# Routed attention and two projections in one kernel: probabilities computed once and turned by TensorE

## The diff under test

The scores of a head are computed once, by query tile. ScalarE takes the exponential straight from them with the row maximum as bias, and its accumulator gives the row sums. TensorE turns the probabilities in float32, 36 blocks of 128x128 per head in nine units of four (one PSUM bank each, three banks in turn). ScalarE copies the `hi` part of a unit from PSUM, VectorE subtracts it from the unit for the `lo` part. v's two parts lie side by side as one stationary operand, so two passes (`hi`, `lo`) give the high and low halves of the output in different partitions; DMAs bring them together and GpSimd adds them. The one-hot rows are made in another way: all six tiles are turned at once, a matmul with `first` marks the first of equal maxima, and the rows go to their place through DRAM. The scale is put into the queries, and GpSimd splits q, k, v, x and the first weights. Operand sets fall from three to two.

```diff
@@ -24,12 +24,18 @@
 LOW1 = 32
-ROW_OH = ROW_M = D + LOW1
+ROW_OH = D + LOW1
 K_OH = ROW_OH + CLUSTERS
-K_ROWS = ROW_M
-K_COLS = ROW_M + 2
-SETS = 3
-HALF = NT // 2 * P
+K_LOW = D + LOW1
+SETS = 2
+HALF_TILES = NT // 2
+HALF = HALF_TILES * P
+UNIT = 4
+UNITS = NT * NT // UNIT
+PT_BANKS = 3
+OH = NT * CLUSTERS
...
-            def move_sums(n):
-                row = D if n % 2 == 0 else 0
-                sp.wait_ge(o_copied, n + 1)
+            def onehots_out(n):
+                sp.wait_ge(q_rows_ready, n + 1)
+                sp.wait_ge(k_rows_ready, n + 1)
                 if n:
-                    sp.wait_ge(sums_in, 16 * n)
-                sp.dma_start(sums_dram.unsqueeze(0), o_sb[row:row + 1, o_slot(n)]).then_inc(sums_out, 16)
-            def spread_sums(n):
-                sp.wait_ge(sums_out, 16 * (n + 1))
-                if n:
-                    sp.wait_ge(inv_ready, n)
-                sp.dma_start(sums[:, :], sums_dram.rearrange("(p j) -> p j", j=NT)).then_inc(sums_in, 16)
+                    sp.wait_ge(parts_moved[(n - 1) % 2], 16 * PART_DMAS * ((n - 1) // 2 + 1))
+                sp.dma_start(oh_dram, oh_rows[0:OH, :, :].bitcast(f32)).then_inc(oh_out, 16)
+            def place_onehots(n):
+                b, p = n % SETS, n % 2
+                sp.wait_ge(oh_out, 16 * (n + 1))
+                if n >= SETS:
+                    sp.wait_ge(scores, NT * (n - SETS + 1))
+                for r, dst in enumerate((qa, ka)):
+                    sp.dma_start(dst[ROW_OH:K_OH, b].bitcast(f32).rearrange("c (j t) -> c j t", t=P),
+                                 oh_dram.rearrange("(j c) r t -> r c j t", c=CLUSTERS)[r]).then_inc(parts_moved[p], 16)
...
-            def move_odd(r):
-                sp.wait_ge(o_copied, 2 * r + 2)
-                sp.wait_ge(sums_out, 16 * (2 * r + 1))
-                sp.dma_start(o_sb[D:P, o_slot(2 * r)], o_sb[D:P, 1]).then_inc(o_moved, 16)
+                sp.dma_start(inv_all[rows].rearrange("p c j -> p (c j)"), inv_dram.unsqueeze(0).to_broadcast([D, S])).then_inc(inv_in, 16)
+            def move_output(n):
+                r = n // 2
+                sp.wait_ge(o_copied, 2 * (n + 1))
+                if n % 2 == 0:
+                    if r:
+                        sp.wait_ge(x_sum_ready, r)
+                    sp.dma_start(o_low[0:D, :], o_sb[D:P, o_slot(n)]).then_inc(low_moved, 16)
+                else:
+                    sp.dma_start(o_low[D:P, :], o_sb[0:D, 1]).then_inc(odd_moved, 16)
+                    sp.wait_ge(low_moved, 16 * (r + 1))
+                    sp.dma_start(o_sb[D:P, o_slot(2 * r)], o_sb[D:P, 1]).then_inc(odd_moved, 16)
...
+            def v_split(n):
                 p = n % 2
+                pool.wait_ge(v_in[p], 16 * (n // 2 + 1))
+                if n >= 2:
+                    pool.wait_ge(pv, 2 * (n - 1))
+                pool.tensor_copy(v_cat[:, p, :, p], v_raw[:, p]).then_inc(v_hi_ready, 1)
                 pool.wait_ge(v_hi_ready, n + 1)
-                pool.tensor_tensor(v_low[:, p, :, p], v_raw[:, p], v_one[:, p, :, p].bitcast(f32),
+                pool.tensor_tensor(v_cat[:, p, :, 1 - p], v_raw[:, p], v_cat[:, p, :, p].bitcast(f32),
                                    ALU.subtract).then_inc(v_lo_ready, 1)
+            def qk_scale(n):
+                pool.wait_ge(qk_in[n % 2], 16 * (n // 2 + 1))
+                pool.tensor_scalar(qk_raw[:, n % 2], qk_raw[:, n % 2], row_scale[:, 0:1], None, ALU.mult).then_inc(qk_scaled, 1)
+            def qk_high(n):
+                pool.wait_ge(qk_scaled, n - 1)
+                pool.wait_ge(parts_moved[n % 2], 16 * PART_DMAS * (n // 2))
+                pool.tensor_copy(qk_hi[:, n % 2], qk_raw[:, n % 2]).then_inc(qk_hi_ready[n % 2], 1)
+            def qk_low(n):
+                pool.wait_ge(qk_hi_ready[n % 2], n // 2 + 1)
+                pool.tensor_tensor(qk_lo[:, n % 2], qk_raw[:, n % 2], qk_hi[:, n % 2].bitcast(f32),
+                                   ALU.subtract).then_inc(qk_lo_ready[n % 2], 1)
+            def x_sum(r):
+                pool.wait_ge(low_moved, 16 * (r + 1))
+                pool.wait_ge(odd_moved, 32 * (r + 1))
+                pool.tensor_tensor(o_sb[:, o_slot(2 * r)], o_sb[:, o_slot(2 * r)], o_low[:, :], ALU.add).then_inc(x_sum_ready, 1)
...
-            def exps(n, i):
-                g = NT * n + i
-                act.wait_ge(scores_t, g + 1)
-                if g >= 3:
-                    act.wait_ge(p_lo_ready, g - 2)
-                act.activation(probs[:, g % 3], st_ps[:, 0:S], ACT.Exp, scale=SCALE).then_inc(exp_ready, 1)
-            def high(n, i):
-                g = NT * n + i
-                act.wait_ge(exp_ready, g + 1)
-                if g >= 3:
-                    act.wait_ge(pv, g - 2)
-                act.activation(p_hi[:, g % 3], probs[:, g % 3], ACT.Copy).then_inc(p_hi_ready, 1)
...
+            def tops_copy(n):
+                act.wait_ge(tops_tr, n + 1)
+                if n:
+                    act.wait_ge(oh_found, n)
+                act.activation(tops_t[0:OH, :], turned_ps(n), ACT.Copy).then_inc(tops_copied, 1)
+            def q_rows(n):
+                act.wait_ge(k_rows_ready, n + 1)
+                if n:
+                    act.wait_ge(oh_out, 16 * n)
+                act.activation(oh_rows[0:OH, 0], turned_ps(n)[:, 0:P], ACT.Relu, scale=MASK).then_inc(q_rows_ready, 1)
+            def exps(g, extra=None):
+                n, j = g // NT, g % NT
+                act.wait_ge(max_ready, g + 1)
+                if extra is not None:
+                    extra()
+                if g >= 2:
+                    act.wait_ge(pt_tr, UNITS * ((g - 2) // NT) + last_unit((g - 2) % NT) + 1)
+                act.activation(probs[g % 2][:, :], s_ps[g % 2][:, 0:S], ACT.Exp, bias=neg_max[:, n % 2, j:j + 1],
+                               accum_out=row_sum[:, n % 2, j:j + 1]).then_inc(exp_ready, 1)
+            def high(n, u):
+                g = UNITS * n + u
+                act.wait_ge(pt_tr, g + 1)
+                if n:
+                    act.wait_ge(pv, 2 * n - (1 if (UNIT * u + UNIT - 1) // NT < HALF_TILES else 0))
+                act.activation(blocks(p_hi, u), pt_ps[g % PT_BANKS][:, :], ACT.Copy).then_inc(p_hi_ready, 1)
+            def o_copy(n, h):
                 p = n % 2
-                act.wait_ge(pv, NT * (n + 1))
+                act.wait_ge(pv, 2 * n + h + 1)
                 if p == 0 and n >= 4:
                     act.wait_ge(x_lo_ready, n // 2 - 1)
                 if p and n >= 2:
-                    act.wait_ge(sums_out, 16 * (n - 1))
-                    act.wait_ge(o_moved, 16 * (n // 2))
-                act.activation(o_sb[:, o_slot(n)], o_ps[:, 0:S], ACT.Identity, bias=sum_bias[:, p:p + 1]).then_inc(o_copied, 1)
...
+            for n in range(2):
+                tops_copy(n)
+                q_rows(n)
+            exps(0)
+            for n in range(NH):
+                for q in range(HALF_TILES):
+                    g, u = NT * n + 2 * q, 3 * q
+                    if q == 0 and n:
+                        o_copy(n - 1, 0)
+                    high(n, u)
+                    if q == 0 and n and n + 1 < NH:
+                        exps(g + 1, extra=lambda: q_rows(n + 1))
+                    elif q == 2 and n + 2 < NH:
+                        exps(g + 1, extra=lambda: tops_copy(n + 2))
+                    else:
+                        exps(g + 1)
+                    if q == 1 and n:
+                        o_copy(n - 1, 1)
+                    high(n, u + 1)
+                    if g + 2 < TILES:
+                        exps(g + 2)
+                    high(n, u + 2)
...
+            def sim_tops(n, h):
+                s = sim_ps(n, h).rearrange("p (j c) -> p j c", c=CLUSTERS)
+                best = sim_max[:, h * NT:(h + 1) * NT]
+                dve.wait_ge(sims, 2 * n + h + 1)
                 if n >= 2:
-                    dve.wait_ge(parts_moved[n % 2], 16 * PART_DMAS * (n // 2))
-                dve.tensor_tensor(qk_lo[:, n % 2], qk_raw[:, n % 2], qk_hi[:, n % 2].bitcast(f32),
-                                  ALU.subtract).then_inc(qk_lo_ready[n % 2], 1)
-            oh = onehot[:, :, :, 0:CLUSTERS].rearrange("p j r c -> p (j r) c")
-            wide = [P, NT * 2, CLUSTERS]
-            def ranked(n):
-                s3 = similarity_ps(n).rearrange("p (j c) -> p j c", c=CLUSTERS)
-                dve.wait_ge(sims, n + 1)
-                dve.tensor_reduce(sim_max[:, :], s3, X, ALU.max).then_inc(oh_step, 1)
-                dve.wait_ge(oh_step, 5 * n + 1)
-                dve.tensor_tensor(sim_rank[:, :, :], s3, sim_max[:, :].unsqueeze(2).to_broadcast(wide), ALU.is_equal).then_inc(oh_step, 1)
-                dve.wait_ge(oh_step, 5 * n + 2)
-                dve.tensor_tensor(sim_rank[:, :, :], sim_rank[:, :, :], rank_ps.unsqueeze(1).to_broadcast(wide),
-                                  ALU.mult).then_inc(oh_step, 1)
-            def one_hot(n):
```

(314 more changed lines are left out.)

431 lines of the change are left out of this document (138 added, 293 removed).

## What the kernel has to compute

```python
B, H, S, D = 2, 8, 768, 64            # 16 clusters per head
q_n, k_n, c_n = (t / (norm(t) + 1e-6) for t in (q, k, centroids))
q_assign = argmax(einsum('bhsd,hcd->bhsc', q_n, c_n), -1)
k_assign = argmax(einsum('bhsd,hcd->bhsc', k_n, c_n), -1)
mask = q_assign[:, :, :, None] == k_assign[:, :, None, :]
scores = where(mask, q @ k.T / sqrt(D), -1e9)
attn = exp(scores - max(scores, -1))
attn = attn / (sum(attn, -1) + 1e-9)
x = (attn @ v)                        # to 1536 tokens x 512
h = x @ w_in1;  g = relu(h) + log1p(exp(-abs(h)));  x = g @ w_out1     # 512 -> 2048 -> 512
h = x @ w_in2;  g = h * clip(h + 3, 0, 6) / 6;      out = g @ w_out2   # float32 throughout
```

## Baseline

| what | value |
| --- | --- |
| median of 3 runs | 848.48 us (846.91 to 858.08) |
| the profiled execution | 850.43 us, its span 848.6 us |
| TensorE, matmuls | busy 826.5 us (97%), 4077 instructions |
| GpSimd | busy 470.1 us (55%) |
| VectorE | busy 449.8 us (53%) |
| ScalarE | busy 368.6 us (43%) |
| granted TensorE clock | 0.99 of full speed |
| first score matmul, first exponential, last exponential (starts) | 15.4, 30.5 and 311.4 us |
| TensorE busy in the stretch from 40 to 280 us | 240 of 240 us |
| TensorE busy in the stretch from 280 to 320 us | 36.7 of 40 us |

### Its profile

One profiled execution on the slowest core, in us unless ns is written; L12 is line 12 of the kernel. 1 busy time (PEld: TensorE's weight loads), 2 busy tenths in 40 slices (PEclk: granted clock), 3 DMA queues, 4 the chain that ended last, 5 costly groups with the idle time before them and its releaser, 6 DMA issues.

```text
span 848.6 us, 12712 instructions
## 1 busy us (share of the span) xinstructions
PE 826.5 (97%) x4077; PEld 687.1 (81%) x4077; DVE 449.8 (53%) x764; ACT 368.6 (43%) x517; POOL 470.1 (55%) x350
## 2 busy tenths in 40 slices
PE   8899999999999999999999999999999999999997
PEld 7688888888888778788788878887888888888886
DVE  4566666666665595544544454446444444444442
ACT  3477788777878854334233333332111211121111
POOL 3366787887879874544444434444444444444441
PEclk9799999999999999999999999999999999999999
DMA  7334554445544213223232222222333342224311
GB/s 206 84 86 103 125 144 115 104 104 126 145 96 129 74 63 125 100 99 98 77 100 93 85 93 91 88 94 99 100 99 99 99 149 89 92 94 147 100 49 50
DMA packets 48923, 87.26 MB, mean 103 GB/s; under 512 B 10976, under 2 KB 13024, under 8 KB 48880
## 3 DMA queue, kind: packets, MB, share of 16 engines
q1 hardware_dynamic: 48624, 86.12, 34.7%
q10 hardware_dynamic: 256, 0.59, 0.3%
HBM read 63.00 MB, written 3.24 MB: 78 GB/s over the span
## 4 chain that ended last, share of the span: by engine, by line
PE 90%; POOL 3%; issue 3%; DVE 1%; ACT 1%; ACTq 0%; DVEq 0%; POOLq 0%
PE o_ps L992 15%; PE sm_ps L992 15%; PE st_ps L973 5%; PE st_ps L974 5%; PE st_ps L975 5%; PE s_ps L974 5%; PE s_ps L975 5%; PE s_ps L973 5%; PE st_ps L941 4%; PE s_ps L928 4%; PE s_ps L930 4%; PE st_ps L943 4%; PE o_ps L958 3%; PE o_ps L963 3%; PE o_ps L960 3%
## 5 line engine op out<-in xcount | busy, mean ns | idle before, releaser
L497 POOL TENSOR_TENSOR w_in_lo<-w_in_raw,w_in_hi 128x512 fp32r<-128x512 f32 x92 | 118.7, 1291 | 270.9 <-DVE w_out_hi L767 270.9
L422 POOL TENSOR_TENSOR p_lo<-probs,p_hi 128x768 fp32r<-128x768 f32 x96 | 181.8, 1909 | 73.7 <-ACT p_hi L550 73.7
L748 DVE TENSOR_REDUCE neg_max<-s_ps 128x1 f32<-128x768 f32 x93 | 89.0, 957 | 86.6 <-PE s_ps L930 85.9
L498 POOL TENSOR_TENSOR w_out_lo<-w_out_raw,w_out_hi 128x512 fp32r<-128x512 f32 x92 | 119.4, 1298 | 0.0
L543 ACT ACTIVATE probs<-st_ps 128x768 f32<-128x768 f32 x96 | 77.8, 811 | 37.1 <-PE st_ps L943 36.0
L973 PE MATMUL st_ps<-x_hi,w_in_hi 128*128 128x512 f32 (+1 forms) x192 | 76.5, 398 | 6.0 <-POOL w_out_lo L498 4.2
L550 ACT ACTIVATE p_hi<-probs 128x768 fp32r<-128x768 f32 x96 | 81.1, 845 | 2.5
L974 PE MATMUL st_ps<-x_lo,w_in_hi 128*128 128x512 f32 (+1 forms) x192 | 76.0, 396 | 0.0
L975 PE MATMUL st_ps<-x_hi,w_in_lo 128*128 128x512 f32 (+1 forms) x192 | 75.9, 396 | 0.0
L849 DVE TENSOR_TENSOR hid_lo<-hid_f,hid_hi 128x512 fp32r<-128x512 f32 x96 | 73.3, 764 | 3.3
L973 PE MATMUL s_ps<-x_hi,w_in_hi 128*128 128x512 f32 (+1 forms) x192 | 74.8, 389 | 0.0
(11 more groups left out here) (127 smaller groups left out, 1885.4 us busy)
## 6 DMA issues: line engine op xcount, KB each, us to landing
w_in_raw<-in_w_in SPq DMA_DIRECT2D x96, 256.0 KB, 2.6
w_out_raw<-in_w_out SPq DMA_DIRECT2D x96, 256.0 KB, 2.8
qk_raw<-in_qk SPq DMA_DIRECT2D x16, 384.0 KB, 3.4
v_raw<-in_v SPq DMA_DIRECT2D x16, 192.0 KB, 3.4
qa<-qk_hi SPq DMA_DIRECT2D x16, 192.0 KB, 2.5
qb<-qk_hi SPq DMA_DIRECT2D x16, 192.0 KB, 3.0
inv_all<-inv_dram SPq DMA_DIRECT2D x16, 192.0 KB, 3.3
out_y<-y_out SPq DMA_DIRECT2D x12, 256.0 KB, 3.3
```

The lines of the kernel that those rows point to most:

```text
L422: pool.tensor_tensor(p_lo[:, g % 3], probs[:, g % 3], p_hi[:, g % 3].bitcast(f32), ALU.subtract).then_inc(p_lo_ready, 1)
L497: pool.tensor_tensor(w_in_lo[:, s], w_in_raw[:, s], w_in_hi[:, s].bitcast(f32), ALU.subtract).then_inc(wl_ready, 1)
L498: pool.tensor_tensor(w_out_lo[:, s], w_out_raw[:, s], w_out_hi[:, s].bitcast(f32), ALU.subtract).then_inc(wl_ready, 1)
L748: dve.tensor_reduce(neg_max[:, n % 2, j:j + 1], score_ps(n, j)[:, 0:S], X, ALU.max, negate=True).then_inc(max_ready, 1)
```

## Forecast, written ahead of the run

TensorE was taken to pace attention: 2.2 us less a head, 35 us over 16 heads, and about 4 us net from start and end, so 848.5 - 39, about 810 us, range 795 to 830.

## Measured

Change in run time: -4.4%.

The changed kernel takes 814.48 us (median of 4 runs, 813.2 to 815.04) against 850.77 us before, measured beside it (4 runs, 846.91 to 858.08): a ratio of 0.9562, 95% interval 0.9492 to 0.9632, so 3.7 to 5.1% faster. The profiled execution took 814.69 us, its span is 812.9 us, 35.7 us shorter than the span before.

The account below looks back on a forecast made before the run.

Parts of the forecast that it names:

- TensorE's work: Attention: TensorE, busy without a gap at 17.5 us a head, sets the pace and has about 15.0 after the change.
- The turns: Attention on TensorE: 36 added float32 turns at 0.12 to 0.15 us each, 4.3 to 5.4 us a head.
- The rival price of 0.25 us each: Attention turns: full 128x128 weight load needs about 0.25 us, giving 19 us a head, about 872 us; chance of slower 0.05.
- The other engines: Attention, per head: VectorE 13.6 us, nearly as full as TensorE; ScalarE about 12.1; GpSimd under 11.
- That they just fit: Attention, between two tiles' turns: the chain score, maximum, exponential takes near 3.7 us per 5 us of TensorE.
- That the loop could be filled: Attention: removed score and v matmuls less added turns shorten the head by 2.2 us, 35 us over 16 heads.
- The start: Before attention: one-hots through DRAM delay the first score some 5 us, but the first exponential no longer waits for all scores.
- the projections keep their time: Projections behind attention: their time stays as it was before the change.
- 15.3 us a head: Attention: length of a head after the change, 2.2 us less than before, 35 us over 16 heads.

## Afterwards

### Why the prediction was right, and where it was not

The prediction was 810 us (795 to 830); 814.5 us was measured.

*The main cause: TensorE's work.* The prediction held that attention, the stage of 16 heads, is paced by TensorE without a gap at 17.5 us a head, that the change leaves TensorE about 15.0 us of work, and took 15.3 for the sum. The mechanism holds: an undisturbed head takes 14.55 us where it took 17.6, and the stretch from the first to the last exponential went from 280.9 to 237.3 us. Of these 43.6 us some 5.6 are two tiles of the projections that now run later, and about 38 are attention's own. That this is TensorE's work is shown from both sides. With 192 matmuls of 384 columns (a third pass over v) put back a head took 16.2 us and the kernel 837.7; with all 576 turns made twice a head took 18.1 us and the kernel 864.6. With 38 us of VectorE's maxima taken away a head still took 14.55 us, and the kernel 811.5.

*The turns.* The turns of the probabilities, 128x128 float32 blocks, were taken at 0.12 to 0.15 us each, from a turn of another shape (a stationary operand of two columns). They cost 0.11 us: six of them lengthen TensorE's sequence by 0.66 us, and six more in the same place by 0.66 us again. The rival price of 0.25 us each, which would have made the change a loss, did not come true. A turn's own row is 0.28 us long, but in a run of turns only the distance of starts is paid. The Trainium skill (TensorE: Matmul & The Clock Gate, Part 4: PE-mode transpose) has about 275 ns for a 128x128 bf16 transpose in one kernel, mostly access latency. The rows here are float32 and 282 ns long, close to that, and 0.11 us between starts shows how much of it is hidden. The same section says that the full clock doesn't engage for transposes. Here 36 of a head's some 100 matmuls are turns and the granted clock is 1.00 in the steady windows; with the turns doubled it was 0.997 over the run. So no harm of that sort is seen among ordinary matmuls; turns alone were not run.

*The other engines.* From 100 to 200 us, in heads of 14.55 us, VectorE is busy 87.84 us (12.8 a head, forecast 13.6), ScalarE 80.32 (11.7, forecast 12.1) and GpSimd 66.63 (9.7, forecast under 11). That they just fit was right, but not quite free: TensorE's weight loads wait 14.9 us in all for exponentials.

*That the loop could be filled.* The prediction treated the saving as matmul time less turns. Its size was about right, but the new flow is part of it. With only the pass over v's low part taken out of the old kernel, 2.1 us of TensorE's work a head, a head got 1.1 us shorter: TensorE waited 0.5 us a head for GpSimd's subtraction (1.9 us a tile) and 0.4 for the maximum that frees the single PSUM tile of the scores. The whole kernel then took 836.8 us against 843.8 (843.0 to 856.5), also because TensorE stopped for 4.4 us behind attention. The change hands the subtraction to VectorE, in nine pieces of 0.68 us a head, and has two score tiles, and neither wait is in its trace from 40 to 260 us. No run changed one of these two alone.

*The start.* The delay of some 5 us by the one-hots' way through DRAM was 7.1 us (first score at 22.5 us, before 15.4), and the first exponential came earlier all the same, at 25.2 and not 30.5 us.

*The step that missed: "the projections keep their time".* They lost 6.4 us between the first and the last copy of outputs: twelve matmuls of a second product take 2.79 us and not 2.72, in code that the change leaves as it was. Shifting every large tile by 64 bytes left this pace as it was (812.6 us), so its cause stays open.

*The term that was mis-sized: 15.3 us a head.* It was 14.55 where nothing disturbed it, so over some 13 such heads the forecast was about 10 us too long. A cost that the prediction had at nothing took most of it back: eight weight loads (2 MB) issued in one head delayed the one-hots' round trip, TensorE stood for 3.15 us, and the granted clock was 0.72 from 202 to 214 us. With the loads spread over four heads the stop and the low clock were gone, and the exponentials took 5.4 us less from first to last.

*How 814 came out near 810.* The sum had 35 us from the heads, 4 from start and end and nothing from the projections. Measured were about 38, 4 and a loss of 6. So the time is near the forecast partly by luck: heads faster than forecast pay for a stop and slower projections that were not forecast.

### What to carry to other kernels

Price a chain of equal TensorE instructions by the distance of their starts, and a new one by doubling it: the rows' own lengths (0.28 us) were two and a half times what a turn cost (0.11 us). Before counting removed matmuls as gain, look at which single buffer or engine stands next: 2.1 us of matmuls a head were worth 1.1 us when taken out of the old flow, and cost 1.6 us when put onto the new one. Read the pace from a stretch without a stop: the average over 120 us gave 15.0 us a head where an undisturbed one takes 14.55. A round trip through DRAM inside a pipeline is better kept clear of bulk loads on the same queue: here spreading them over four heads removed a stop and the low clock behind it.

### What was not expected of the hardware

The clock fell after a short stop: TensorE was idle for 3.15 us until 203.9 us of the run, after 160 us of nearly full work, and the stretch from 202 to 214 us had a granted clock of 0.72, a mean of both levels (1.2 and 2.4 GHz). The score pairs behind the stop took 0.64 to 0.79 us from start to start and not 0.35 to 0.44. A stop does not always bring this: in the projections TensorE stood for 1.95 us twice, and the granted clock was 1.00 from 358 to 370 us around the first and 0.86 from 454 to 466 us around the second.

The two accumulating products of the projections have the same shapes in both kernels, yet starts in the second are 0.2325 us apart after the change and 0.2267 before it, without any wait in the trace.
